# Two small VectorE operations of an attention stage rewritten in the form with an accumulator output

## The diff under test

Both operations are written as `tensor_scalar` with an accumulator output into a new tile `unused` (128 x 2), which nothing reads. The addition of 1e-9 stays an addition. The widening was a plain copy of a broadcast input; it becomes the addition of 0.0 to the same input. With `accum_out` the second operation (`op1=ALU.add`) is the one by which the accumulator sums over the free dimension. The increments of `norm_order` and `widened` stay at these operations. The values written to `denominator` and `inverse` are the same, and nothing is moved.

```diff
@@ -193,6 +193,7 @@
         denominator = attn("denominator", [P, 2, 2], F32)
         inverse = attn("inverse", [P, 2, P], F32)
         inverse_T = attn("inverse_T", [P, 2, P], F32)
+        unused = attn("unused", [P, 2], F32)
@@ -624,7 +625,8 @@
             def denominators(it, k):
                 s = steps(it, k)
                 dve.wait_ge(exps_ready, 2 * s + 2)
-                dve.tensor_scalar_add(denominator[:, k % 2, :], total[:, k % PROBS_RING, :], 1e-9).then_inc(norm_order, 1)
+                dve.tensor_scalar(denominator[:, k % 2, :], total[:, k % PROBS_RING, :], 1e-9, None, op0=ALU.add, op1=ALU.add,
+                                  accum_out=unused[:, 0:1]).then_inc(norm_order, 1)
@@ -636,8 +638,9 @@
                 dve.wait_ge(norm_order, 2 * steps(it, k) + 3)
                 if due(steps(it, k) - 1):
                     dve.wait_ge(inverse_spread, steps(it, k) - 1)
-                dve.tensor_copy(inverse[:, k % 2, :].rearrange("p (h d) -> p h d", h=2),
-                                denominator[:, k % 2, :].unsqueeze(2).to_broadcast([P, 2, DH])).then_inc(widened, 1)
+                dve.tensor_scalar(inverse[:, k % 2, :].rearrange("p (h d) -> p h d", h=2),
+                                  denominator[:, k % 2, :].unsqueeze(2).to_broadcast([P, 2, DH]), 0.0, None,
+                                  op0=ALU.add, op1=ALU.add, accum_out=unused[:, 1:2]).then_inc(widened, 1)
```

## What the kernel has to compute

```python
batch, n_heads, seq, head_dim = (2, 8, 768, 64);  n_sink, window = (4, 128)
scores = q @ k.T / sqrt(64), kept where key < 4 or 0 <= query - key < 128, else -1e9
a = exp(scores - max);  a = a / (sum(a) + 1e-09);  x = a @ v          # (1536, 512)
h = x @ moe_w_in;   x = (h * clip(h + 3, 0, 6) / 6) @ moe_w_out       # 512 -> 2048 -> 512
h = x @ moe2_w_in;  x = (h / (1 + exp(-1.702 h))) @ moe2_w_out
```

## Baseline

| what | value |
|---|---|
| median of 3 runs | 671.95 us |
| profiled execution: span from first to last instruction | 667.9 us |
| what lies around the span, run time less span | 1.8 to 4.4 us over the three runs, 4.05 at the median |
| TensorE busy | 641.1 us, 96% of the span |
| VectorE busy | 286.0 us, 43%; most of it in the first 140 us |
| ScalarE busy | 246.6 us, 37% |
| GpSimd busy | 155.3 us, 23% |
| mean granted TensorE clock | 0.982 of 2.4 GHz |

### Its profile

The page is one execution under the profiler, slowest core; times in us unless marked ns, Lnnn a source line. Parts: engine busy times, 40 slices in busy tenths (PEclk is TensorE's granted clock), DMA queues, the critical chain, the costliest instruction groups (busy, mean ns, idle before and its releaser), DMA issues.

```text
span 667.9 us, 9785 instructions
## 1 busy us (share of the span) xinstructions
PE 641.1 (96%) x3264; PEld 522.2 (78%) x3264; DVE 286.0 (43%) x695; ACT 246.6 (37%) x574; POOL 155.3 (23%) x94
## 2 busy tenths in 40 slices
PE   3888899999999999999999999999999999999997
PEld 3666667778888888888888888888888888888885
DVE  6999988752222332223333364222332222422222
ACT  5676666764442332223222242222322223322221
POOL 6555454215441000000366665000000000000000
PEclk9999888999999999999999999999999999999999
DMA  8343431203221000000022221000010000010001
GB/s 313 148 155 123 149 116 55 86 4 124 95 94 64 0 1 1 0 1 0 31 94 94 94 86 41 0 1 1 0 64 0 1 1 0 9 54 0 0 0 63
DMA packets 12701, 36.16 MB, mean 54 GB/s; under 512 B 1408, under 2 KB 1920, under 8 KB 12672
## 3 DMA queue, kind: packets, MB, share of 16 engines
q1 hardware_dynamic: 12672, 35.79, 15.1%
HBM read 32.64 MB, written 3.15 MB: 54 GB/s over the span
## 4 chain that ended last, share of the span: by engine, by line
PE 91%; DVE 5%; issue 2%; ACT 1%; DMA 0%; POOL 0%; SPq 0%; DVEq 0%; ACTq 0%
PE psum L805 13%; PE psum L806 13%; PE psum L807 13%; PE psum L836 7%; PE psum L838 7%; PE psum L835 7%; PE psum L834 7%; PE psum L839 6%; PE psum L840 6%; PE psum L786 4%; PE psum L745 3%; PE psum L766 3%; DVE denominator L627 2%; PE psum L775 2%; PE psum L762 1%
## 5 line engine op out<-in xcount | busy, mean ns | idle before, releaser
L702 DVE TENSOR_TENSOR gated_split<-gated,gated_split 128x512 fp32r<-128x512 f32 x96 | 74.8, 780 | 182.1 <-ACT gated_split L556 182.1
L805 PE MATMUL psum<-x_split,weights 128*128 128x512 f32 x384 | 149.8, 390 | 0.0
L807 PE MATMUL psum<-x_split,weights 128*128 128x512 f32 x384 | 149.6, 390 | 0.0
L806 PE MATMUL psum<-x_split,weights 128*128 128x512 f32 x384 | 149.6, 390 | 0.0
L556 ACT ACTIVATE gated_split<-gated 128x512 fp32r<-128x512 f32 x96 | 60.7, 632 | 191.3 <-PE psum L840 95.7
L444 POOL TENSOR_TENSOR weights<-stage,weights 128x1024 f32 x28 | 70.8, 2527 | 58.3 <-ACT weights L562 55.4
L805 PEld LDWEIGHTS psum<-x_split,weights 128*128 128x128 f32 x384 | 72.1, 188 | 15.0 <-issue 0.2
L807 PEld LDWEIGHTS psum<-x_split,weights 128*128 128x128 f32 x384 | 72.1, 188 | 15.0
L806 PEld LDWEIGHTS psum<-x_split,weights 128*128 128x128 f32 x384 | 72.2, 188 | 14.9
L838 PE MATMUL psum<-weights,gated_split 128*128 128x512 f32 x192 | 74.9, 390 | 0.8 <-DVE gated_split L702 0.8
L840 PE MATMUL psum<-weights,gated_split 128*128 128x512 f32 x192 | 74.8, 390 | 0.0
(11 more groups left out here) (61 smaller groups left out, 795.9 us busy)
## 6 DMA issues: line engine op xcount, KB each, us to landing
stage<-w SPq DMA_DIRECT2D x32, 512.0 KB, 3.2
k_raw<-kT SPq DMA_DIRECT2D x14, 392.0 KB, 4.7
q_raw<-qT SPq DMA_DIRECT2D x14, 384.0 KB, 5.1
values<-v_keys SPq DMA_DIRECT2D x8, 384.0 KB, 3.0
out<-y_stage SPq DMA_DIRECT2D x12, 256.0 KB, 2.1
k_raw<-kT SPq DMA_DIRECT2D x2, 264.0 KB, 3.5
q_raw<-qT SPq DMA_DIRECT2D x2, 256.0 KB, 4.2
k_raw<-kT SPq DMA_DIRECT2D x2, 128.0 KB, 2.1
```

The costliest lines, as they stand in the source:

```text
L702: dve.tensor_tensor(gated_split[:, f % 2, 1, :], gated[:, f % 2, :], gated_split[:, f % 2, 0, :].bitcast(F32), ALU.subtract).then_inc(g_re ...
L805: pe.matmul(h, w_high_d, x_split[:, 0, d, :], start=d == 0, stop=False)
L806: pe.matmul(h, w_high_d, x_split[:, 1, d, :], start=False, stop=False)
L807: last = pe.matmul(h, w_low_d, x_split[:, 0, d, :], start=False, stop=d == DB - 1)
```

## On the chip

The edit saved 3.7% of the run time.

The changed kernel takes 646.26 us (median of 4 runs, 646.13 to 646.58) against 672.14 us of the kernel before (median of 4, 669.7 to 673.26). The ratio is 0.963, 95% interval 0.9603 to 0.9658: faster by 25.9 us, where 23.0 were forecast (649, range 643 to 660). The measured time lies inside the range.

What follows compares the result with a forecast made beforehand. FFNs were taken as TensorE-bound; in attention, VectorE additions and widenings were held by GpSimd subtractions. Savings of 17.1 + 3.3 + 1.8 + 1.0 - 0.2 = 23.0 us gave span 644.9, with 4.05 around it 649 us, range 643 to 660.

Steps and rivals of the forecast that it cites:

- Part 1: VectorE in the attention stage: additions and widenings in the new form are not held by GpSimd; 31 us of holds go.
- Part 2: VectorE: accumulator reads and a slower widening cost 0.22 us a step, 10.6 us of VectorE time over 48 steps.
- Part 3: PE needs 12.38 us a head pair at full clock, barely hiding VectorE's 12.1; 4.14 us to win in each of five.
- Part 4: Casts keep their form and are held next, cast to cast 2.35 us at least; costs 0.4 us a head pair.
- Part 5: The k_raw load makes a cast wait 0.6 us in every second head pair: 0.3 us a head pair.
- Part 6: Sum of savings: middle head pairs 17.1, first 3.3, last 1.8, before it 1.0, tail -0.2; 23.0 us in all.
- The last step: From span to time: span 644.9 us plus the 4.05 us around it at the median gives 649 us.
- Rival B: Attention stage: holds go but half-speed stretches stay, one for each head pair; saving 11.4 us, 660.5 us; chance 0.12.
- Rival C: VectorE: the new form is held like the old one, so the kernel is slower by 5.9 us, 678 us; chance 0.05.
- Rival D: VectorE: the widening is freed, the two-column addition is still held; saving 10 us, 662 us; chance 0.07.

Runs made afterwards that it cites:

- the kernels with one operation each: Kernel before with only the addition in the accumulator form: 652.6 us, ratio 0.9705; with only the widening in it: 669.98 us, ratio 0.9983.
- short subtractions: GpSimd's subtractions for k and q cut to 2 columns, most low parts left out: 644.33 us from the kernel before, 642.3 us from the changed one.

## Looking back

### Why the prediction was right, step by step

- **Part 1**, neither operation is held: right. The maxima of 146 and 288 ns show it, the kernels with one operation each show that it is the form, and the short subtractions that GpSimd is the cause. The exception that the Trainium skill makes in "SBUF — State Buffer", "Who interferes with whom", for the form with an accumulator output holds here.
- **Part 2**, the cost of 0.22 us a step: three times too high. It is 0.07, since the read runs beside the next instruction. The widening's lost speed was right at 0.05 to 0.07. The Trainium skill, "VectorE: DVE Perf Modes", "The perf-mode tier table", led to an estimate of 0.07 as well. In the middle head pairs it is hidden in any case.
- **Part 3**, PE's 12.38 us as the pace: right; the changed kernel reaches 12.37 with short subtractions, and 12.71 as it is.
- **Part 4**, the casts become what is held: right, 20 of 28, up to 1.07 us in the middle head pairs. It costs at most 12.71 - 12.37 = 0.34 us a head pair where 0.4 was taken; the 12.37 are those without GpSimd's long subtractions.
- **Part 5**, the load of k_raw: 0.3 us a head pair was taken, and VectorE stood idle before the k casts for 0.5 us in all 14. The kernel with short subtractions has the same loads and reaches 12.37. This term was nothing.
- **Part 6**, the sum. Middle head pairs 5 x (16.52 - 12.71) = 19.0 instead of 17.1; the first 17.59 - 15.69 = 1.9 instead of 3.3, since held casts of 1.26 to 1.75 us took the place of the additions there; the last 14.37 - 12.58 = 1.8 as forecast; before it 0.7 instead of 1.0; the tail 0.0 instead of -0.2. The sum is 23.4 of span, against 23.0. That closeness is partly luck: the middle head pairs were 1.9 too low, mostly for the loads, and the first head pair 1.4 and the start 0.3 too high.
- **The last step** was wrong too, from span to time: "with the 4.05 us around the span at the median". That is 1.8 us in every run with both numbers. The profiled execution was one of the fastest of before, and the median one was longer by 2.2 us inside the span. 644.9 and 1.8 would have been 646.7, 0.4 above the measured time. The error was in taking an uneven kernel's one trace for its median.
- Rival B (half-speed stretches stay) fell with the clock of 1.00. Rival C fell with part 1. Rival D did not happen, but its price was wrong: an addition still held would have left 670, not 662.

### What to carry to other kernels

Where small VectorE operations have a median of 0.16 us and a mean of 0.57, as here, list what runs on GpSimd when they are long. In this kernel a copy, cast or scalar operation from SBUF to SBUF that issued behind a GpSimd subtraction was held until that ended, even one of two columns. Change the form of the short ones on the path (0.07 us here) and leave the long ones, where the slower form costs as much as the hold. Free the first one in the queue before the later ones, as a hold that is taken from one instruction is handed to the next of the old form.

### What was not expected of the hardware

- The accumulator read of 72 to 84 ns behind each operation runs beside the next one and took no VectorE time from start to start.
- A reciprocal costs 6.2 ns a column (156 ns for 2 columns, 937 for 128), against 0.20 us from start to start for a widening of 128 columns.
- A reciprocal right behind the addition it waits for stretches mask to mask by 0.4 us (0.82 against 0.42), though the two take only 0.15 and 0.17.
- An addition of the old form that issues 0.03 us ahead of GpSimd's start escapes, one 0.04 us behind it doesn't. The start of GpSimd at 97.40 is in the earlier trace rows, and this is the addition that escaped:

```profile
97.37 0.15 DVE L627 TENSOR_SCALAR denominator<-total 128x2 f32<-128x2 f32 x1
```

- Execution to execution the kernel before differs by up to 8.5 us (666.36 to 674.89 over 13 runs of one chip), the changed one by 0.45 over its 4. The spread goes with the granted clock, 0.992 in the runs of 666.36 and 667.06 and 0.97 in that of 674.89, and the two traces of before hold the same additions. So it lies in how many held pairs are followed by a half-speed stretch, more than in which operations are held. Why the clock falls behind one pair and not behind a like one is not shown.
